# Row transposes of the tile behind a small tile: step 5 instead of step 6, in a fused long convolution with two expert layers

### Which function is being tuned?

```python
# attention: x (4, 5696, 128) convolved with h (5696, 128), by FFT along the sequence
Yf = rfft(x, n=2*S, axis=1) * rfft(h, n=2*S, axis=0)[None]
x = irfft(Yf, n=2*S, axis=1)[:, :S, :].reshape(N, D)       # N = 22784, D = 128

# first expert layer: (token, expert) pairs taken in order of logit, N/8 tokens to each expert
for e in range(8):
    out[mask] = np.maximum(x[mask] @ w1[e], 0.0) @ w2[e]    # F = 1024

# second expert layer: argmax routing, counts differ by expert, scaled by the gate
gate_w = softmax(x @ w_gate)[arange(N), expert_idx]
for e in range(8):
    mask = expert_idx == e
    out[mask] = gate_w[mask, None] * (np.maximum(x[mask] @ w1[e], 0.0) @ w2[e])
```

### What was edited?

In a small tile (256 rows) the three parts of preparing the next tile's rows (transposes on TensorE, high half on ScalarE, low half on VectorE) stand behind step f = 4 in place of f = 5, on all three engines. In a big tile they stay behind f = 5. The tile behind a small one is always a big one. The amount of work is the same.

```diff
+        def rows_at(T):
+            return 5 if T == T2 else 4
...
             def tile(k, j, T, before, after, last):          # TensorE
...
-                    if f == 5 and not last:
+                    if f == rows_at(T) and not last:
                         x_T(k + (j + 1) // BODY, (j + 1) % BODY, after)
...
             def body2(k):                                    # ScalarE
...
-                        if f == 5 and not last:
+                        if f == rows_at(T) and not last:
                             x_hi(t + 1, 1 - u, after)
...
             def body2(k):                                    # VectorE
...
-                        if f == 5 and not last:
+                        if f == rows_at(T) and not last:
                             if upto(t, 1):
                                 dve.wait_ge(m_rdy[1], t)
                             x_lo(t + 1, 1 - u, after)
```

### Where does the old version spend its time?

One profiled execution on the slowest core, in us unless ns is written; L12 is line 12 of the kernel. 1 busy time (PEld: TensorE's weight loads), 2 busy tenths in 40 slices (PEclk: granted clock), 3 DMA queues, 4 the chain that ended last, 5 costly groups with the idle time before them and its releaser, 6 DMA issues.

```text
span 2142.8 us, 31451 instructions
## 1 busy us (share of the span) xinstructions
PE 1892.4 (88%) x9649; PEld 1380.1 (64%) x9649; DVE 1248.0 (58%) x3941; ACT 923.8 (43%) x1966; POOL 667.5 (31%) x608
## 2 busy tenths in 40 slices
PE   7997999699623989898989898989599999999997
PEld 3443555355411767676767676878488888888885
DVE  2325999122367676777776767212466666666664
ACT  2336999122111334343433333545255555555543
POOL 0001000000053335555555554565223333332232
PEclk9998999899855999999999999999799999999998
DMA  9988998799784011111111111111688878888761
GB/s 252 332 284 233 273 274 248 178 228 223 213 294 173 20 40 30 47 30 47 31 48 31 48 31 56 46 41 34 216 270 263 264 263 272 260 263 271 230 213 64
DMA packets 138464, 355.36 MB, mean 166 GB/s; under 512 B 20551, under 2 KB 65227, under 8 KB 115053
## 3 DMA queue, kind: packets, MB, share of 16 engines
q1 hardware_dynamic: 106173, 260.58, 40.1%
q10 hardware_dynamic: 11696, 57.94, 8.2%
q0 software_dynamic: 20480, 35.44, 5.5%
HBM read 246.67 MB, written 108.09 MB: 166 GB/s over the span
## 4 chain that ended last, share of the span: by engine, by line
PE 60%; issue 12%; POOL 9%; DVE 8%; DMA 7%; SPq 2%; ACT 1%; ACTq 1%; POOLq 0%; DVEq 0%
PE bank L971 8%; PE bank L973 8%; PE bank L972 8%; PE bank L887 6%; POOL sorted L1675 5%; DMA arena<-in_dft_inv_dram 4%; PE bank L745 4%; PE bank L732 4%; POOL xr L1666 3%; PE bank L811 2%; PE bank L743 2%; PE bank L718 2%; PE bank L719 2%; PE bank L908 2%; PE bank L790 2%
## 5 line engine op out<-in xcount | busy, mean ns | idle before, releaser
L1161 ACT ACTIVATE arena<-bank 128x356 f32<-128x356 f32 x512 | 239.6, 468 | 433.5 <-PE bank L910 430.3
L887 PE MATMUL bank<-arena 128*128 128x356 f32 x1024 | 397.4, 470 | 0.0
L1545 DVE SCALAR_TENSOR_TENSOR hlo<-bank,hhi 128x512 fp32r<-128x512 f32 (+1 forms) x480 | 275.9, 583 | 205.9 <-ACT hhi L1194 202.7
L1194 ACT ACTIVATE hhi<-bank 128x512 fp32r<-128x512 f32 (+1 forms) x480 | 246.2, 513 | 264.7 <-PE bank L973 262.2
L1703 POOL DMA_INDIRECT out_dram<-orow,slot x192 | 188.6, 982 | 430.3 <-DVE slot L1606 384.0
L1666 POOL DMA_INDIRECT xr<-conv_y,idx x192 | 213.2, 1110 | 171.1 <-PE bank L851 106.8
L908 PE MATMUL bank<-xhi,wsp 128*128 128x356 f32 x512 | 256.0, 500 | 4.7 <-DVE xlo L1278 4.7
L1675 POOL DMA_INDIRECT sorted<-arena,slot x192 | 195.9, 1021 | 133.9 <-DVE slot L1324 75.2
L971 PE MATMUL bank<-xhi,wsp 128*128 128x512 f32 (+1 forms) x480 | 179.7, 374 | 5.9 <-DMA wsp<-w_split 2.6
L887 PEld LDWEIGHTS bank<-arena 128*128 128x128 f32 x1024 | 183.1, 192 | 0.7
L1647 POOL TENSOR_TENSOR wsp<-arena,wsp 128x1024 fp32r<-128x1024 f32 x16 | 42.2, 2640 | 440.4 <-ACT wsp L1111 440.4
(11 more groups left out here) (228 smaller groups left out, 3524.1 us busy)
## 6 DMA issues: line engine op xcount, KB each, us to landing
wsp<-w_split SPq DMA_DIRECT2D x120, 1024.0 KB, 6.2
a_in<-spec_a SPq DMA_DIRECT2D x90, 320.0 KB, 4.3
spec_a<-aout ACTq DMA_DIRECT2D x16, 1600.0 KB
spec_b<-zout SPq DMA_DIRECT2D x90, 256.0 KB, 4.6
arena<-spec_b SPq DMA_DIRECT2D x16, 1280.0 KB
arena<-in_moe_w_dram SPq DMA_DIRECT2D x32, 512.0 KB, 5.0
w_split<-wsp ACTq DMA_DIRECT2D x16, 1024.0 KB, 6.0
xin<-in_x_dram SPq DMA_DIRECT2D x16, 640.0 KB
```

The source lines that it names most:

```text
L887: r = mm(bank[Z1[t % 2]][:, 0:T1], w2raw[u][:, f * D:(f + 1) * D], h32[:, f, :], start=(f == 0), stop=(f == FC - 1))
L1161: nc.scalar.activation(h32[:, f, :], bank[H1[q % len(H1)]][:, 0:T1], ACT.Relu).then_inc(m_hh[0], 1)
L1194: nc.scalar.activation(hh[:, f, 0:T], bank[f % 4][:, 0:T], ACT.Relu).then_inc(m_hh[1], 1)
L1545: v.scalar_tensor_tensor(hl[:, f, 0:T], bank[f % 4][:, 0:T], 0.0, hh.bitcast(F32)[:, f, 0:T], ALU.max, ALU.subtract).then_inc(m_hl[1], 1)
```

### How long did it take before?

| | before |
|---|---|
| device time, median of 3 | 2138.63 us (2129.71 to 2144.73) |
| the profiled execution: its own time | 2144.61 us |
| its span in the trace | 2142.8 us |
| mean granted clock of TensorE | 0.941 |
| TensorE matmuls busy | 1892.4 us, 88% |
| VectorE busy | 1248.0 us, 58% |
| ScalarE busy | 923.8 us, 43% |
| GpSimd busy | 667.5 us, 31% |
| DMA, mean over the span | 166 GB/s |

### What was expected?

TensorE was taken to bound the kernel where the change acts. Closing 24 gaps of 0.33 us gives 8.0 us, about 7.5 us allowing for the layer's start: 2138.6 - 7.5 = 2131.1 us, range 2121 to 2141.

### What happened to the run time?

New time over old: 0.9952, so close to no change.

The changed kernel took 2126.68 us (median of 8 runs) against 2137.07 us for the kernel before (8 runs). The ratio of the comparable runs is 0.9952, 95% interval 0.9931 to 0.9973. That is 10.3 us less (2137.07 x 0.0048), with an interval of 6 to 15 us. Forecast were 7.5 us less and 2131.1 us. Of the 4.4 us between 2131.1 and 2126.68, 1.6 us is the kernel before, whose median is now 2137.07 instead of 2138.63 us.

What follows compares the result with a forecast made beforehand.

Steps and rivals of the forecast that it cites:

- What bounds the layer: Between 1700 and 1800 us TensorE is busy 99.12 of 100 us at full clock; only its idle time can be won.
- the gap at the end of each small tile: TensorE idles 0.33 us until VectorE's low half is done; with the low half early by 0.5 us, the gap closes.
- no new wait arises: On VectorE the step-6 low part moves behind the low half, to about 1774.7, and is first needed near 1775.5.
- The danger I named as the way to a slower kernel: VectorE's low half delays freeing banks; TensorE keeps its gap, gets a second of 0.33 us per small tile, about 2147 us.
- The sum: 24 small tiles x 0.33 us = 8.0 us, about 7.5 us as the first few may give less: 2131.1 us.

### Why was the prediction right?

**What bounds the layer: right.** In the second expert layer TensorE is busy nearly all the time (99.12 of 100 us in the stretch from 1700 to 1800 us), and the prediction said that only its idle time can be won. The direction holds, but the busy column is no bound for the gain: it leaves 0.88 us idle in 100, and 1.7 us in 100 were won. In the whole layer the time outside it fell by 3.2 us and the layer by 9.8, because the record of the last matmul before a gap covers part of the gap. With that layer alone taken from the traces, first to last row transpose, the kernel went from 582.1 to 572.3 us and 572.1 us in two profiles, with the same instructions in it.

**The main cause: the gap at the end of each small tile.** TensorE waited there for the low half of the next tile's rows, the last link of a chain of transposes on TensorE, high half on ScalarE and low half on VectorE. Before, this chain ended 0.4 us too late at 24 places, 9.7 us in all, of which the waits view lists 8.1. With the chain one small step (0.7 us) earlier the low half ended 0.55 us before the matmul that needs it, where 0.5 had been forecast; to the weight load that waits for it the room is about 0.3 us, which is 0.7 less 0.4. The 24 waits are gone. Moved one step the other way, the same waits came to 25.1 us and the layer became 17.0 us longer (ratio 1.0067, interval 1.0037 to 1.0097), again 24 x 0.7. So the place responds as a chain with a deadline does: once it is early nothing more is won, and every microsecond behind it is paid one to one.

**That no new wait arises: right, and the room ends one step further.** The low part of step f = 5, pushed behind the rows' low half, was in time: it was issued at 1866.30 and took 0.4 us, and its matmuls come at 1867.64, 0.9 us later, where about 0.8 had been forecast. With all three parts yet one step earlier (f = 3), VectorE fell behind with the low parts of the hidden layer and 3.8 us of the 10 were lost. The danger I named as the way to a slower kernel is real, but it did not arise at f = 4, and even at f = 3 the layer stayed 6.1 us shorter than before.

**The sum: right in kind, too small by 2.3 to 2.5 us.** I counted the idle time, 24 x 0.33 = 8.0 us, and took off 0.5 us for the start of the layer. No such allowance was due, for all 24 places had the gap (8.1 us). The rest, 1.9 us or 0.08 us a gap, is what the idle time leaves out. It starts at the end of the weight load before the gap, whose record is 0.19 us long, while without a gap the next load comes 0.12 us behind that one's start: 0.07 us are lost before the idle time begins. Taken from load to load, each gap cost 0.406 us on average and all of them 9.7. The listed waits plus 1.9 us, a figure taken from the kernel before, fit the other variants: with the transposes alone moved, 6.1 us of waits and 572.1 + 6.1 + 1.9 = 580.1 us, measured 580.1; with the low half alone put back, 5.6 us and 579.6, measured 579.6; moved to f = 6, 25.1 us and 599.1, measured 599.1. That it fits to 0.1 us is partly luck, for the layer's first wait for weights alone differed by 0.4 us between these runs. The Trainium skill, TensorE: Matmul & The Clock Gate, section Step-by-step: what each phase is for, says that TensorE pulls a weight load ahead of a running matmul, so that the next weights load meanwhile; the trace agrees, for inside a tile each weight load starts with the matmul before it, and behind a gap it starts alone.

**Which engine's move pays.** With only the transposes moved behind f = 4 the layer took 580.1 us, with transposes and high half 579.6, with all three 572.1. Each engine keeps its own order, and the chain advances only as far as the last one left behind allows. But moving only the transposes, and only by 0.35 us into the middle of step f = 5, gave 573.3 us. ScalarE's order makes the difference: it takes the relu of f = 5 ahead of the high half. Placed behind f = 4, the transposes stand ahead of the layer-1 matmuls of f = 5 and push its relu back, from 1.90 to 1.47 us ahead of the small tile's last matmul; in the middle of f = 5 they stand behind these matmuls and leave it at 1.89.

**The whole, and what was luck.** 10.3 us less in the timed runs (interval 6 to 15) and 9.8 to 10.0 us in the layer agree. The layer's own gain accounts for the timed one; the timed interval is too wide to exclude a few microseconds either way in the stages ahead of it, in which the change touches nothing. The stated range, 2121 to 2141 us, came from the scatter of single runs and would have held a gain of nothing too, so that the time fell into it proves little. The case rests on the 24 waits and on the layer's length in the traces.

### What carries over to other kernels?

Where one engine is at its limit, list the waits that repeat once a tile, follow each to the last link of its chain, and ask how much earlier the chain must start. Move it by that much and no more, and move the step on every engine of the chain, or put its first link where no other engine's order holds the chain back. Measure a gap on TensorE from the start of one weight load to the start of the next, against the same distance where there is no gap; the idle time leaves out a part and the busy column hides more. Where the expected gain is below the scatter of the timed runs, measure the stretch between two fixed instructions of the trace: here it agreed to 0.2 us in two profiles, where single runs scattered by 15. Look also at the waits inside the stretch that the change does not touch, as the first one for weights here (3.0 to 4.2 us).

One thing was not tried. The first matmul of a tile reads only the high half of the rows (bank<-xhi), the second is the first to read the low half (bank<-xlo), and the kernel waits for the low half ahead of both. A wait placed between them would give the chain more room without moving anything.

### What did the runs show of the hardware?

A gap listed as 0.23 to 0.34 us of idle time on TensorE held the next weight load back by 0.07 us more than that, and one listed as 1.05 us did the same (mean distance from load to load 1.23 us, against 0.12 without a gap). Behind the load there was no further price: from it to the start of the second matmul it took 0.34 us behind a gap of either length and 0.35 without one. From the end of VectorE's low half to the weight load that waited for it there were 0.12 to 0.13 us in three kernels (1774.99 to 1775.11, 1794.24 to 1794.37, 1774.48 to 1774.61). None of these gaps moved the mean granted clock, which was 0.99 in the layer with them and without them. And transposes in the middle of a step cost no more than at its end: the four output transposes between the layer-1 and layer-2 matmuls of one step took 0.36 us of issue (1769.83 to 1770.19), as the row transposes do at a step's end in the changed kernel (1864.36 to 1864.72).
